# Turning attention outputs in paired 64-column matmuls, 128-token routing tiles, first loads reordered, and two weight pieces moved behind the attention

### Which function is being tuned?

```python
# attention: q, k, v [4, 8, 576, 64]
ret = (q @ k^T / sqrt(64)) * Dmat          # Dmat[i, j] = gamma_h ** (i - j) for i >= j, else 0
x = concat_heads(ret @ v)                  # [4, 576, 512]
# experts: w_gate [512, 8], w_local [512, 1], w1 [8, 512, 1024], w2 [8, 1024, 512]
logits = x @ w_gate
fresh_e = argmax(logits[b, s])
e = fresh_e if s == 0 or sigmoid(x @ w_local)[b, s] < 0.5 else prev_e
out[b, s] = softmax(logits[b, s])[e] * (relu(x[b, s] @ w1[e]) @ w2[e])
# last layer: w_in [512, 1024], w_spatial [576, 576], w_out [512, 512]
u, v = split(relu(out @ w_in)); v_n = layernorm(v)
result = (u * (w_spatial @ v_n + b_spatial)) @ w_out
```

### What was edited?

The turning matmul takes 64 tokens as its stationary side instead of 96; two of them fill the lower and the upper 64 partitions of one 128-token slot, 5 slots a pair (10 matmuls instead of 6). In every other sequence the slots begin 64 tokens later, so that the half slots of two sequences share one routing tile: 18 tiles of 128 tokens instead of 24 of 96. Three slots are turned at the end of the pair itself, two in the next pair; the rows go out in two transfers a pair. SyncE issues the first pair's k and v by token before the decay constants (two of their loads move from ScalarE's queue to SyncE's), and a pair's weight piece is the one before. So 14 of the 16 pieces fall inside the attention; the last two are loaded at its end, their high parts made by ScalarE behind the last rows, their low parts by GpSimd after the first four gathers of the expert loop.

```diff
-CHUNK = 96
+CHUNK = 128
...
-        turn_ps = [ps[0:C, bank, 0:(NC // 2) * (P + G)].rearrange("p (c w) -> p c w", c=NC // 2) for bank in (5, 7)]
+        TURNS = [range(0, 3), range(3, RN)]
+        turn_ps = [ps[:, bank, 0:len(of) * (P + G)].rearrange("p (c w) -> p c w", c=len(of)) for bank, of in zip((5, 7), TURNS)]
...
+        INSIDE = 2 * NP_E - 2
...
# SyncE, loads of pair n
-                if n == 0:
-                    sp.dma_start(consts[:, 0:R], consts_dram[:, P:P + R]).then_inc(q_decay_in, 16)
-
-                sp.wait_ge(k_scaled, n + 1)
+
+                if n >= 2:
+                    sp.wait_ge(k_scaled, n - 1)
                 sp.dma_start(kn_in[:, u, :, :],
                              k_n[ds(n, 1)][:, 0:MAIN, :].rearrange("a (c p) r -> p (a c) r", p=R)).then_inc(kn_here[u], 16)
...
+                if n == 0:
+                    sp.dma_start(consts[:, 0:R], consts_dram[:, P:P + R]).then_inc(q_decay_in, 16)
+                    sp.dma_start(consts[:, R:Q_END - P], consts_dram[:, P + R:Q_END]).then_inc(decays_rest_in, 16)
+                    sp.dma_start(consts[:, FIRST_END - P:DECAYS - P], consts_dram[:, FIRST_END:DECAYS]).then_inc(inside_rest_in, 16)
...
-                weights_in(n)
+                if 0 < n <= INSIDE:
+                    weights_in(n - 1)
+            for piece in range(INSIDE, 2 * NP_E):
+                weights_in(piece)
...
# GpSimd
-            for n in range(2 * NP_E):
+            for n in range(INSIDE):
                 whole_lo(n, 2 * n + 2)
...
             for t in range(4):
                 gathered(t)
+            for n in range(INSIDE, 2 * NP_E):
+                whole_lo(n, 2 * n + 2)
...
# TensorE
-            def turn_and_logits(n, half):
+            def turn_and_logits(n, part):
...
-                for c in range(NC // 2):
-                    t = half * (S // 2) + c * C
-                    mm = nc.tensor.matmul(turn_ps[half][:, c, :], x_turned[:, u, t:t + C], ident_gate[:, hp, :])
+                for slot in TURNS[part]:
+                    for side, d in enumerate(heads):
+
+                        block = min(max(2 * slot + side - shift, 0), S // DH - 1)
+                        mm = nc.tensor.matmul(turn_ps[part][d, slot - TURNS[part][0], :],
+                                              x_turned[:, u, block * DH:(block + 1) * DH], ident_gate[:, hp, :])
...
                 if c == 1 and n:
-                    turn_and_logits(n - 1, 0)
                     turn_and_logits(n - 1, 1)
-                if c == RN - 1 and n == NPAIRS - 1:
+                if c == RN - 1:
                     turn_and_logits(n, 0)
...
# ScalarE
             for n in range(NPAIRS):
+                if n:
+                    rows_of(n - 1, 1)
                 if n + 1 < NPAIRS:
                     for h in range(2):
                         scale_k(n + 1, h)
-                if n:
-                    rows_of(n - 1, 0)
-                    rows_of(n - 1, 1)
+                if 0 < n <= INSIDE:
+                    for part in range(2):
+                        weights_hi(n - 1, part, 2)
+                rows_of(n, 0)
+            rows_of(NPAIRS - 1, 1)
+            for n in range(INSIDE, 2 * NP_E):
                 for part in range(2):
                     weights_hi(n, part, 2)
-            rows_of(NPAIRS - 1, 0)
-            rows_of(NPAIRS - 1, 1)
```

More of the change, by code:

```diff
@@ L61, in build @@
     C = CHUNK
-    NC = S // C
     R = STEP
@@ L72, in build @@
     assert all((T + n * (P - 1)) // P + E - n <= TILES for n in range(1, E + 1))
-    assert S % C == 0 and B % 2 == 0 and H % 4 == 0 and E & (E - 1) == 0
+    assert T % C == 0 and C == P and S % C == DH and DH == P // 2 and B % 2 == 0 and H % 4 == 0 and E & (E - 1) == 0
     HP = H // 2
@@ L163, in build @@
     prob_of = place("prob_of", [P, NJ, B], F32)
-    lists_sb = place("lists_sb", [NT, 2, C], F32)
     lists_tok = place("lists_tok", [NJ * B, 2, P], F32)
     slot_now = place("slot_now", [P, NJ], I32)
+    lists_at = cursor[0]
     b_rows = place("b_rows", [P, S], F32)
+    bias_end, cursor[0] = cursor[0], lists_at
+    lists_sb = place("lists_sb", [NT, 2, C], F32)
+    cursor[0] = bias_end
     zero = place("zero", [P, 1], F32)
@@ L183, in build @@
     x_turned = place("x_turned", [P, 2, S], F32)
-    x_sb = place("x_sb", [C, 2, NC, P + G], F32)
+    x_sb = place("x_sb", [C, 2, RN, P + G], F32)
     x_sb_end = cursor[0]
@@ L516, in _ @@
                              v_n[ds(n, 1)][:, MAIN:S, :].rearrange("a p r -> p (a r)")).then_inc(v_here[hp], 16)
+                if n == 0:
+                    sp.dma_start(consts[:, 0:R], consts_dram[:, P:P + R]).then_inc(q_decay_in, 16)
+                    sp.dma_start(consts[:, R:Q_END - P], consts_dram[:, P + R:Q_END]).then_inc(decays_rest_in, 16)
+                    sp.dma_start(consts[:, FIRST_END - P:DECAYS - P], consts_dram[:, FIRST_END:DECAYS]).then_inc(inside_rest_in, 16)
                 if n == 1:
                     sp.dma_start(consts[:, DECAYS - P:NCONST - P], consts_dram[:, DECAYS:NCONST]).then_inc(consts_in, 16)
-                weights_in(n)
+                if 0 < n <= INSIDE:
+                    weights_in(n - 1)
+            for piece in range(INSIDE, 2 * NP_E):
+                weights_in(piece)
             for t in range(SURE, TILES):
                 sp.dma_start(y_slots[t * P:(t + 1) * P, :], no_rows).then_inc(y_filled, 16)
-            sp.dma_start(b_rows[:, :], b_spatial.rearrange("(a s) -> a s", a=1).broadcast_to([P, S])).then_inc(bias_in, 16)
             sp.wait_ge(lists_ready, 1)
@@ L532, in _ @@
                              lists.rearrange("a (b s) -> b a s", b=B)[b + 1:b + 2, :, FULL:S]).then_inc(lists_in, 16)
+            sp.dma_start(b_rows[:, :], b_spatial.rearrange("(a s) -> a s", a=1).broadcast_to([P, S])).then_inc(bias_in, 16)
             with sp.Fori(2, E) as e:
@@ L597, in _ @@
             for u in range(2):
-                pool.wait_ge(x_stored[u], 16 * (BP // 2) + 1)
+                pool.wait_ge(x_stored[u], 32 * (BP // 2) + 1)
             def gather_x(t):
@@ L740, in state_of @@
                 if c == 0:
-                    pe.wait_ge(k_scaled, n + 3)
+                    pe.wait_ge(k_scaled, n + 1)
                     pe.wait_ge(v_here[hp], 32 * (2 * i + b2 + 1))
@@ L768, in output @@
                 mm.then_inc(out_ready, 1)
-            def turn_and_logits(n, half):
-                hp, u = n % HP, n % 2
-                pe.wait_ge(out_copied, steps_before(n) + 2 + (-(-(S // 2) // R) if half == 0 else RN))
+            def turn_and_logits(n, part):
+                b, hp, u = n // HP, n % HP, n % 2
+                shift = b % 2
+                tokens = min((TURNS[part][-1] + 1) * P - shift * DH, S)
+                pe.wait_ge(out_copied, steps_before(n) + 2 - (-tokens // R))
                 if n:
-                    pe.wait_ge(rows_copied, 2 * n + half)
-                elif half == 0:
+                    pe.wait_ge(rows_copied, 2 * n + part)
+                elif part == 0:
                     pe.wait_ge(gate_in, 32)
                     pe.wait_ge(idents_ready, 1)
-                for c in range(NC // 2):
-                    t = half * (S // 2) + c * C
-                    mm = nc.tensor.matmul(turn_ps[half][:, c, :], x_turned[:, u, t:t + C], ident_gate[:, hp, :])
+                for slot in TURNS[part]:
[3 more added lines that the diff above has]
+                                              x_turned[:, u, block * DH:(block + 1) * DH], ident_gate[:, hp, :])
                 mm.then_inc(turned, 1)
@@ L1063, in _ @@
                           allow_slow_non_contiguous=True).then_inc(gate_in, 16)
-            act.dma_start(consts[:, R:Q_END - P], consts_dram[:, P + R:Q_END]).then_inc(decays_rest_in, 16)
-            act.dma_start(consts[:, FIRST_END - P:DECAYS - P], consts_dram[:, FIRST_END:DECAYS]).then_inc(inside_rest_in, 16)
             act.wait_ge(ident_in, 16)
@@ L1074, in _, with rows_of @@
                 act.sem_inc(x_stored[u], 1)
-            def rows_of(n, half):
+            def rows_of(n, part):
                 b, hp, u = n // HP, n % HP, n % 2
-                act.wait_ge(turned, 2 * n + half + 1)
-                if half == 0:
-                    act.wait_ge(x_stored[u], 16 * (n // 2) + 1)
+                act.wait_ge(turned, 2 * n + part + 1)
+                if part == 0:
+                    act.wait_ge(x_stored[u], 32 * (n // 2) + 1)
                     act.wait_ge(logits_added, n + 1)
-                nc.scalar.copy(x_sb[:, u, half * (NC // 2):(half + 1) * (NC // 2), :], turn_ps[half]).then_inc(rows_copied, 1)
-                if half:
+                nc.scalar.copy(x_sb[:, u, TURNS[part][0]:TURNS[part][-1] + 1, :], turn_ps[part]).then_inc(rows_copied, 1)
+                if part:
                     act.wait_ge(rows_copied, 2 * (n + 1) + 1)
-                    act.dma_start(x_rows[ds(b * S, S), hp * P:(hp + 1) * P].rearrange("(c p) d -> p c d", p=C),
```

(26 more changed lines are left out.)

### Where does the old version spend its time?

The page is one execution under the profiler, slowest core; times in us unless marked ns, Lnnn a source line. Parts: engine busy times, 40 slices in busy tenths (PEclk is TensorE's granted clock), DMA queues, the critical chain, the costliest instruction groups (busy, mean ns, idle before and its releaser), DMA issues.

```text
span 656.6 us, 12973 instructions
## 1 busy us (share of the span) xinstructions
PE 639.4 (97%) x4265; PEld 555.9 (85%) x4266; DVE 264.5 (40%) x619; ACT 195.6 (30%) x372; POOL 339.4 (52%) x199
## 2 busy tenths in 40 slices
PE   7999998999999999999999999998999999999997
PEld 6799997978888888888888888787988998998996
DVE  4566666822223242233332322347362264066040
ACT  2355542022222122122122222244432434234112
POOL 1433442565599999999999969895030020000000
PEclk8999999799999999999999999999999999999999
DMA  9999994158343443443444433422021021100102
GB/s 268 312 339 347 348 355 160 33 166 291 108 136 136 144 141 131 144 140 132 144 131 142 143 119 107 131 86 65 1 81 65 1 64 49 33 1 16 49 1 81
DMA packets 59798, 87.60 MB, mean 133 GB/s; under 512 B 5792, under 2 KB 33088, under 8 KB 59648
## 3 DMA queue, kind: packets, MB, share of 16 engines
q1 hardware_dynamic: 41760, 63.97, 30.5%
q0 software_dynamic: 3440, 11.27, 6.0%
q10 hardware_dynamic: 14560, 11.82, 5.6%
HBM read 71.05 MB, written 17.84 MB: 135 GB/s over the span
## 4 chain that ended last, share of the span: by engine, by line
PE 90%; DVE 4%; ACT 2%; issue 2%; DMA 1%; ACTq 1%; DVEq 0%
PE ps L860 34%; PE ps L850 23%; PE ps L732 5%; PE ps L781 4%; PE ps L897 3%; PE ps L857 3%; PE ps L861 3%; PE ps L766 2%; PE ps L848 2%; PE ps L851 2%; PE ps L760 2%; PE ps L878 2%; PE ps L1038 1%; PE ps L746 1%; PE ps L709 1%
## 5 line engine op out<-in xcount | busy, mean ns | idle before, releaser
L634 POOL TENSOR_TENSOR w_lo<-stage,w_hi 128x1024 f32 x48 | 115.2, 2400 | 8.0 <-POOL w_hi L632 8.0
L632 POOL TENSOR_TENSOR w_hi<-stage,zero 128x1024 f32 x48 | 92.7, 1930 | 5.8 <-issue 5.8
L850 PE MATMUL ps<-w_lo,w_hi 128*128 128x288 f32 (+1 forms) x252 | 86.0, 341 | 0.0
L580 POOL TENSOR_TENSOR w_lo<-stage,w_hi 128x1024 fp32r<-128x1024 f32 x16 | 37.8, 2363 | 69.8 <-ACT w_hi L1097 69.8
L860 PE MATMUL ps<-w_lo,xt_hi 128*128 x184 | 72.8, 396 | 0.0
L860 PE MATMUL ps<-w_lo,ht_hi 128*128 x184 | 72.8, 395 | 0.0
L1456 DVE TENSOR_TENSOR xt_lo<-ps,xt_hi 128x512 fp32r<-128x512 f32 x25 | 17.3, 692 | 119.4 <-ACT xt_hi L1134 119.4
L850 PE MATMUL ps<-w_hi,w_lo 128*128 128x288 f32 (+1 forms) x189 | 64.6, 342 | 0.0
L850 PE MATMUL ps<-w_hi 128*128 128x288 f32 (+1 forms) x189 | 64.5, 341 | 0.0
L1147 ACT CAST ht_hi<-ps 128x512 fp32r<-128x512 f32 x50 | 26.9, 591 | 125.5 <-PE ps L897 125.5
L860 PE MATMUL ps<-w_hi,ht_hi 128*128 x161 | 63.7, 396 | 0.0
(11 more groups left out here) (205 smaller groups left out, 1412.9 us busy)
## 6 DMA issues: line engine op xcount, KB each, us to landing
stage<-in_w SPq DMA_DIRECT2D x64, 512.0 KB, 3.5
y_slots<-y_sb ACTq DMA_DIRECT2D x24, 256.0 KB, 2.2
q_blocks<-in_q_t SPq DMA_DIRECT2D x32, 144.0 KB, 5.6
k_in<-in_k_t SPq DMA_DIRECT2D x16, 288.0 KB, 6.3
x_rows<-x_sb ACTq DMA_DIRECT2D x16, 288.0 KB, 8.4
kn_in<-in_k_n SPq DMA_DIRECT2D x16, 256.0 KB, 6.5
v_in<-in_v_n SPq DMA_DIRECT2D x16, 256.0 KB, 5.4
out<-out_sb SPq DMA_DIRECT2D x16, 256.0 KB, 2.0
```

Of the source, the lines that this page charges most:

```text
L580: nc.gpsimd.tensor_tensor(lo, stage[:, n % HP, :], hi.bitcast(F32), ALU.subtract).then_inc(split_done, 1)
L632: nc.gpsimd.tensor_tensor(hi, stage[:, j % HP, :], zero[:, 0:1].broadcast_to([P, PIECE]), ALU.add).then_inc(hi_done, 1)
L634: nc.gpsimd.tensor_tensor(lo, stage[:, j % HP, :], hi.bitcast(F32), ALU.subtract).then_inc(split_done, 1)
L850: nc.tensor.matmul(to, *p, start=False, stop=False)
```

### How long did it take before?

| | us |
|---|---|
| time, median of 3 runs (lowest to highest) | 659.01 (658.96 to 659.02) |
| the profiled execution's own time | 658.43 |
| its span in the trace | 656.6 |
| TensorE (PE) busy in the span | 639.4 |
| VectorE (DVE) busy | 264.5 |
| ScalarE (ACT) busy | 195.6 |
| GpSimd (POOL) busy | 339.4 |

### What did the forecast say?

In the attention TensorE was taken as busy without a gap and the DMA engines as full. The terms 5 + 2 + 1.4 + 2.1 - 0.5 gave 10 us saved, so 649 us; no range was given, only a slower rival at about 666.

### Did it help?

About level: a run takes 0.36% more time than it did.

The changed kernel is slower by a little: 660.75 us median (658.91 to 664.10, 19 runs) against 658.59 us (656.45 to 660.76, 19 runs) of the kernel before beside it; ratio 1.0036, 95% interval 1.0024 to 1.0048, about 2.2 us. The runs of each kernel spread over 4 to 5 us, so single profiles are read for what happens in them, and times from the medians. The profiled execution of the changed kernel took 662.11 us, its span is 660.3 us; it is 1.4 us above the median of its kernel.

A forecast was written before the change was run, and what follows sets the result against it.

The forecast's parts named there:

- Two splits of 2.36 us delay the gathers, which run ahead of the tiles: 0.5 us lost: Expert loop, GpSimd: two weight splits delay its gathers, but these run ahead of the tiles; 0.5 us allowed as lost.
- Turning in paired 64-column matmuls saves 0.27 to 0.42 us a pair: Attention, TensorE: five overlapping matmul pairs take 1.15 to 1.3 us instead of 1.57, saving 4.3 to 6.7 us over 16.
- Transfers hold some of it back, 5 of about 6 us remain: Attention: a pair's 1,920 KB take 5.7 us at 344 GB/s with DMA engines full; 5 us taken as the gain.
- Loading k by token ahead of the constants gives back 2 us: Attention start: the first state product waits 2.78 us for scaled k; issuing that load earlier gives back 2 us.
- The last addition without a split beside it, 1.4 us: Attention end: the last logits addition takes 1.68 us beside a GpSimd split; moving that split away is worth 1.4 us.
- The routing gains 2.1 us: Routing: 18 tiles instead of 24 cut 19 one-hot operations to 14, about 1.3 us, and smaller steps by perhaps 0.8.
- halves that don't overlap: Rival, attention: ten turning matmuls cost 2.3 us instead of 1.57, 12 us more, about 666 us in all; no chance given.

### Why was the prediction wrong?

The forecast was 649 us, 10 us faster; measured were 660.75 against 658.59 us. The main cause of the loss is the place of two weight splits: put after GpSimd's first four gathers, they delay the splits of expert 2's weights, and TensorE waits 5.1 us for them. With those two splits moved ahead of the routing and all else kept, the kernel took 655.69 us, 3.1 us less than the 658.79 of the kernel before beside it (1.9 by the ratio of the runs, 0.9971); with nothing but the two pieces moved in the kernel before, it took 660.50, 1.7 us more (2.6 by the ratio, 1.0039).

- **Two splits of 2.36 us delay the gathers, which run ahead of the tiles: 0.5 us lost.** This is the step that failed and that turned a gain into a loss. The gathers do run ahead, but they aren't what the delay hits. Once the last gather has landed, GpSimd goes on to the splits of experts 2 to 7. Before the change its fourth split for expert 2 ended at 190.69 us and TensorE asked for it at 192.18; 1.5 us was all that there was. The change brought TensorE there 3.1 us sooner and GpSimd's fourth split 3.5 us later (194.21), so 6.6 us met a slack of 1.5. In the profiled execution the term was 5.1 us of waiting plus 1.8 us at the lower clock, not 0.5; by the medians, moving the two splits is worth 5.1 us. Not all of the delay is the splits' own time: 2.1 of the 3.5 us are a last gather that was slow to land, and with the two pieces moved in the kernel before the wait was 2.28 us. TensorE had shown no wait for GpSimd in the whole expert loop, and a list of waits says nothing of how near one is.
- **Turning in paired 64-column matmuls saves 0.27 to 0.42 us a pair.** Right: two groups of 0.70 and 0.47 us take the place of 1.57, 0.40 less, or 6.4 us over 16 pairs. The Trainium skill ("TensorE: Matmul & The Clock Gate", Part 3 on packing small matmuls) says that matmuls whose outputs lie in different column groups run concurrently; the trace agrees: two of them together take 0.23 us (ten in 1.17), one of 96 tokens with the same 137 columns took 0.26 (six in 1.57).
- **Transfers hold some of it back, 5 of about 6 us remain.** The direction was right and the size wrong, and this is the second step that failed: nothing remained. From the first state product to the last output product the attention took 95.2 us before (10.65 to 105.87) and 95.6 after (8.76 to 104.33). The DMA engines were already full, at 344 GB/s in a late stretch, while TensorE was full too, and relieving TensorE alone gave nothing. In the changed kernel the list of waits has 6.2 us for k, and TensorE was busy 10.12 of 12 us late in the attention. With 12 weight loads left out a pair took 5.34 us and the last turning came 6.5 us earlier. I had worked out 5.7 us a pair at 344 GB/s, against 5.89 before, which leaves 3 us over 16 pairs, and still took 5. Those 3 us went too, because the rate fell: at the 328 GB/s that the changed kernel moved between 24 and 96 us (342 before), the 1,920 KB of a pair take 6.0 us, and 95.6 us for 16 pairs are 6.0 each.
- **Loading k by token ahead of the constants gives back 2 us.** It gave 1.9 at its place (first state product at 8.76 us, 10.65 before). At the last output product 1.5 us of it were left; as the transfers pace the pairs between the two, the traces don't tell how much of this term reached the end of the attention.
- **The last addition without a split beside it, 1.4 us.** The addition fell from 1.68 to 0.38 us, but the rows that it needs waited 5.3 us for the store of an earlier pair to leave their buffer, behind the transfers of the attention's end; from the end of the last output to that of the last addition it was 5.0 us instead of 3.9. The wait went when 12 weight loads were left out. Which transfers hold that store up, the two pieces or the rows of zeros for the slots issued beside it, was not tried.
- **The routing gains 2.1 us.** It gained 1.9 (16.3 us from the last addition to the slot table before, 14.4 after), and another 0.7 came between the table and the first expert product (7.2 before, 6.5 after).

So the lead into the experts was 3.1 us (1.5 from the attention, 1.1 lost behind it, 2.6 from the routing on) where about 10 were forecast, and the way of GpSimd turned it into a loss. With that one term right, the forecast would still have been some 7 us too low, most of it in the attention, where 7 us were forecast and 1.5 came. The strongest rival that the prediction named, halves that don't overlap, did not come about.

### What carries over to other kernels?

Before work is put on an engine "that has time", follow that engine to the next thing that it must deliver, and compare when it ends with when it is asked for: a difference of 1.5 us shows up in no list of waits, and both a later producer and an earlier consumer use it up. Where two resources are full in one stage, price a relief of one by what the other still needs, and count no more than that leaves.

### What did the runs show of the hardware?

- A wait of 5.14 us left TensorE at a granted clock of 0.61 for the next 5 us and cost 1.8 us on top; waits of 2.28 and 3.50 us at the same place cost nothing more (from the second on, their first products start 0.23 us apart, and the granted clock behind both is 1.00). Three waits in three runs are no rule of where the clock falls.
- A logits addition of VectorE with both inputs in the on-chip buffer takes 0.2 us, or 0.38 us in two parts, alone; beside a GpSimd split it ended only just behind the split, once in each of two runs (1.68 us before the change, 1.55 us with the splits put there again). VectorE's work that reads the matmul results ran beside splits at its usual 0.42 us. "GPSIMD Engine Reference" of the Trainium skill (section Specifications) names contention with VectorE instructions that have two inputs there; the rows agree.
- In the attention the changed kernel moved 321 to 344 GB/s between 24 and 84 us, the kernel before 336 to 349, with the DMA engines full in both (busy shares 1.09 to 1.11). Its loads also took longer to land (k 8.2 us in the median, 6.3 before). From 96 to 104 us it was the other way round, 390 for 360 GB/s. Why the rate is lower over most of the attention stays open.
